# Two-level experts in float32: 20 products over 2x4x3 blocks in place of Strassen's 7 over 2x2x2

## What was changed

The first product of a pair of 128 hidden columns is now made for all 1152 tokens at once: the weights are 2x4 blocks of 128x128, the tokens 4x3 blocks of 128x384, and the result 2x3 blocks, from 20 block products in place of 24. Each of the 20 is three matmuls of 384 columns. The 20 token operands are made once, ahead of the experts (15 of their sums on GpSimd, 4 on VectorE), and stay in SBUF; the 20 weight operands of each pair are 5 plain blocks and 13 sums made by GpSimd (two of the plain ones are used twice), all split in high and low. The products run through four PSUM banks in turn, some of them onto what the bank holds; ScalarE copies five bank states out and VectorE makes twelve additions of a bank to six partial results. The second product takes nine tiles of 128 tokens for each pair, with three banks in turn, and VectorE drains each tile to `acc` once per pair, where before it did so once per two pairs. TensorE alternates: one block product of the next pair, then half a tile (one of two inner blocks) of the present pair. The gate's steps and the normalisation rounds are placed anew in that order. The last tile of the last pair is still made in two halves.

```diff
+SLOTS = [
+    ("c2", 2, 1), ("c0", 0, 1), ("a10", 1, 1), ("d2", 3, 1), ("m", 2, 0), ("a01", 0, 0), ("d3", 1, 0), ("a02", 3, 0),
+    ("b3", 0, 0), ("a11", 2, 0), ("a03", 1, 0), ("t2", 3, 0), ("q", 0, 1), ("a01", 2, 1), ("t3", 1, 0), ("s4", 3, 0),
+    ("b2", 2, 0), ("a11", 0, 0), ("c3", 1, 0), ("all", 3, 0),
+]
+SINGLES = ["a01", "a02", "a03", "a10", "a11"]
+SUMS = ["c0", "c2", "c3", "d2", "d3", "b2", "b3", "q", "m", "s4", "t2", "t3", "all"]
+FLIP = (11, 13, 14, 16, 19)
+COPIES = [(0, "k10"), (1, "n5"), (2, "c11"), (6, "c01"), (17, "c12")]
+ADDS = [
+    (3, "c02", "n5", "+"), (7, "c01", "c01", "r"), (8, "c01", "c01", "+"), (9, "c11", "c11", "-"),
+    (10, "c02", "c02", "r"), (11, "c11", "c11", "-"), (14, "c00", "n5", "r"), (15, "c10", "k10", "+"),
+    (16, "c02", "c02", "-"), (18, "c12", "c12", "-"), (18, "c10", "c10", "-"), (19, "c00", "c00", "-"),
+]
+ADD_AFTER = [("cp", 2), ("cp", 4), ("ad", 2), ("cp", 3), ("ad", 1), ("ad", 4), ("cp", 2), ("cp", 1), ("ad", 5), ("cp", 5),
+             ("ad", 8), ("ad", 7)]
+BANK_READ = {0: ("ad", -3), 1: ("cp", 0), 2: ("ad", -1), 3: ("ad", 0), 4: ("cp", 1), 5: ("cp", 2), 6: ("cp", 3),
+             7: ("ad", 1), 10: ("cp", 4), 11: ("ad", 2), 12: ("ad", 3), 13: ("ad", 4), 14: ("ad", 5), 15: ("ad", 6),
+             18: ("ad", 7), 19: ("ad", 8)}
+RESULTS = ["c01", "c11", "c02", "c12", "c10", "c00"]
+RESULT_ADD = [3, 6, 9, 10, 11, 12]
+TILES = [3, 4, 5, 6, 7, 8, 0, 1, 2]
...
+PAIR_DVE = [
+    ("lo", 3), ("lo", 4), ("drain", 0), ("lo", 5), ("add", 0), ("drain", 1), ("drain", 2), ("add", 1), ("drain", 3),
+    ("add", 2), ("add", 3), ("drain", 4), ("add", 4), ("lo", 0), ("add", 5), ("drain", 5), ("lo", 1), ("drain", 6),
+    ("add", 6), ("add", 7), ("drain", 7), ("add", 8), ("lo", 2), ("drain", 8), ("add", 9), ("add", 10), ("add", 11),
+]
+PAIR_ACT = [
+    ("hi", 3), ("hi", 4), ("cp", 0), ("hi", 5), ("cp", 1), ("cp", 2), ("w2", 0), ("w1", 0), ("cp", 3), ("hi", 0),
+    ("w1", 1), ("hi", 1), ("w1", 2), ("hi", 2), ("cp", 4),
+]
+START_DVE = [
+    ("y", 0), ("y", 1), ("x", 0), ("y", 2), ("y", 3), ("x", 5), ("y", 4), ("y", 5), ("y", 6), ("y", 7), ("sum", 0),
+    ("sum", 1), ("sum", 2), ("sum", 3), ("x", 1), ("x", 3), ("x", 2), ("x", 4), ("x", 6), ("add", 0), ("x", 7),
+    ("x", 8), ("x", 9), ("add", 1), ("add", 2), ("x", 10), ("add", 3), ("x", 11), ("add", 4), ("x", 13), ("add", 5),
+    ("x", 14), ("lo", 0), ("x", 16), ("x", 19), ("lo", 1), ("add", 6), ("add", 7), ("add", 8), ("lo", 2), ("add", 9),
+    ("add", 10), ("add", 11),
+]
...
+        zfh, o = at_("zfh", W20, [P, 2, T], F32R)
+        zfl, o = at_("zfl", o, [P, 2, T], F32R)
...
+            def load_n(m, i, w1, w2):
+
+                if isinstance(m, int) and m < 2:
+                    sp.wait_ge(c1_lo, 4 * SL + 2 * m - 2)
+                    sp.wait_ge(c1_sum, 8 * SL + 4 * m - 4)
+                else:
+                    sp.wait_ge(u_lo, 2 * m - 2)
+                for f in range(2):
+                    sp.dma_start(rcn[i][:, f, :, :], w1[f]).then_inc(ld_n[i], 16)
+                sp.wait_ge(c2_lo, 2 * SL + m - 1)
+                sp.dma_start(rc2[i][:, :, :], w2).then_inc(ld_c2[i], 16)
...
+            def pair_sums(m, i):
+
+                pool.wait_ge(ld_n[i], 16 * (m - i) + 32)
+                if isinstance(m, int) and m < 2:
+                    pool.wait_ge(prod, 7 * (4 * SL - 1 + m))
+                else:
+                    pool.wait_ge(chain, NPROD * m - NPROD)
+                raw, w = rcn[i], w1s[i]
+                at = lambda name: SUMS.index(name)
+                one = lambda name: w[:, at(name), :]
+                two = lambda name: w[:, at(name):at(name) + 2, :]
+                both = lambda a: a.unsqueeze(1).to_broadcast([P, 2, P])
+
+                def put(to, a, b, op, after=0):
+                    if after:
+                        pool.wait_ge(u_sum, 10 * m + after)
+                    pool.tensor_tensor(to, a, b, op).then_inc(u_sum, 1)
+
+                put(two("q"), raw[:, 1, 0:2, :], raw[:, 1, 2:4, :], ALU.add)
+                put(one("c0"), raw[:, 0, 0, :], raw[:, 1, 0, :], ALU.add)
+                put(two("c2"), raw[:, 0, 2:4, :], raw[:, 1, 2:4, :], ALU.add)
+                put(two("d2"), raw[:, 0, 2:4, :], both(raw[:, 1, 0, :]), ALU.subtract)
+                put(two("b2"), raw[:, 0, 2:4, :], both(raw[:, 0, 0, :]), ALU.add)
+                put(one("s4"), one("q"), one("m"), ALU.add, 1)
+                put(one("m"), one("m"), raw[:, 1, 0, :], ALU.add, 6)
+                put(two("t2"), raw[:, 0, 2:4, :], both(one("s4")), ALU.add, 6)
+                put(one("all"), one("b3"), raw[:, 0, 1, :], ALU.add, 5)
+                put(one("all"), one("all"), one("t2"), ALU.add, 9)
+
+            def pair_lo(m, i, sums_):
+
+                if sums_:
+                    pool.wait_ge(u_hi, 3 * m + 3)
+                    pool.tensor_tensor(w1s_l[i][:, :, :], w1s[i][:, :, :], w1s_h[i][:, :, :].bitcast(F32),
+                                       ALU.subtract).then_inc(u_lo, 1)
+                else:
+                    pool.wait_ge(u_hi, 3 * m + 1)
+                    flat = rcn[i][:, :, :, :].rearrange("p f k c -> p (f k) c")
+                    pool.tensor_tensor(w1g_l[i][:, :, :], flat[:, 1:1 + NSING, :], w1g_h[i][:, :, :].bitcast(F32),
+                                       ALU.subtract).then_inc(u_lo, 1)
+
...
+            pair_sums(0, 0)
+            pair_lo(0, 0, False)
+            pair_lo(0, 0, True)
+            pair_sums(1, 1)
+            pool.wait_ge(prod, 7 * 4 * SL)
+            pool.wait_ge(y_drained, Y_FIRST)
+            sub, add = ALU.subtract, ALU.add
+            x_put(1, xt(1, 0), xt(0, 0), sub)
+            x_put(0, xt(2, 0), xt(1, 0), sub)
+            x_put(18, xt(1, 0), xt(3, 0), sub)
+            weights2_lo(0, 0)
+            pool.wait_ge(y_drained, Y_ALL - KT)
+            x_put("q", xt(0, 1), xt(3, 1), sub)
+            x_put("p", xt(2, 0), xt(2, 1), add)
+            x_put(9, xt(3, 1), xt(1, 1), sub)
+            x_put(8, xt(0, 1), xc[:, 1, :], sub, 1)
+            x_put(6, part_t[:, 0, :], xc[:, 1, :], sub, 4)
+            x_put(11, part_t[:, 1, :], xt(1, 0), sub, 5)
+            x_put(4, xc[:, 11, :], xt(3, 1), sub, 9)
+            pool.wait_ge(y_drained, Y_ALL)
+            x_put(10, xt(3, 2), xc[:, 6, :], sub, 8)
+            x_put(14, xc[:, 18, :], xt(3, 2), add, 3)
+            x_put(12, xt(2, 2), xc[:, 14, :], sub, 12)
+            x_put(17, xt(1, 2), xc[:, 14, :], sub, 12)
+            x_put(15, part_t[:, 1, :], xc[:, 14, :], sub, 12)
+            for j in X_POOL:
+                x_low(j)
+            pair_lo(1, 1, False)
+            pair_lo(1, 1, True)
+
+            def period(p, i, final=False, next_=True):
+
+                if final:
+                    return
+                if next_:
+                    pair_sums(p + 2, i)
+                weights2_lo(p + 1, 1 - i)
+                if next_:
+                    pair_lo(p + 2, i, False)
+                    pair_lo(p + 2, i, True)
+
+            for q_ in range(4):
+                period(q_, q_ % 2)
             with pool.Fori(1, E - 1) as e:
-                expert(e, False)
-            expert(E - 1, True)
+                for q_ in range(4):
+                    period(4 * e + q_, q_ % 2)
+            for q_ in range(4):
+                period(NPAIR - 4 + q_, q_ % 2, q_ == 3, q_ < 2)
...
+            def result_hi(r, n):
+
+                act.wait_ge(added, NAD * n + RESULT_ADD[r])
+                if isinstance(n, int) and n == 0:
+                    act.wait_ge(unit_done, 4 * SL)
+                else:
+                    act.wait_ge(tile_ready, NTT * n - NTT + 3 * (r // 2 + 1))
+                act.activation(result_place(RESULTS[r], 0), part[RESULTS[r]][:, :], ACT.Relu).then_inc(r_hi, 1)
...
+            def chain_add(a, n):
+
+                j, to, src, how = ADDS[a]
+                dve.wait_ge(chain, NPROD * n + j + 1)
+                dve.wait_ge(copied if ADD_AFTER[a][0] == "cp" else added, counted(ADD_AFTER[a], n))
+                bank, to, src = CHAIN[SLOTS[j][1]][:, 0:N1], part[to][:, :], part[src][:, :]
+                if how == "-":
+                    dve.scalar_tensor_tensor(out=to, in0=bank, scalar=-1.0, in1=src, op0=ALU.mult, op1=ALU.add)\
+                        .then_inc(added, 1)
...
+            def result_lo(r, n):
+
+                dve.wait_ge(r_hi, NRES * n + r + 1)
+                dve.scalar_tensor_tensor(out=result_place(RESULTS[r], 1), in0=part[RESULTS[r]][:, :], scalar=0.0,
+                                         in1=result_place(RESULTS[r], 0).bitcast(F32), op0=ALU.max, op1=ALU.subtract)\
+                    .then_inc(r_lo, 1)
...
+            def drain_tile(k, p, e, first):
+
+                dve.wait_ge(tile_ready, NTT * p + k + 1)
+                i = TILES[k]
+                here, y = acc[:, i, :], ps_y[:, k % 3, :]
+                if isinstance(p, int) and p == 0:
+                    dve.tensor_copy(here, y).then_inc(tile_drained, 1)
```

(234 more changed lines are left out.)

507 lines of the change are left out of this document (234 added, 273 removed), and 4 rows, old and new, of the table START_ACT.

## The computation

```python
def _moe2_ref(x, w_gate, w1, w2):          # x 1152x512, w1 8x512x1024, w2 8x1024x512
    N, D = x.shape
    E = w_gate.shape[1]
    logits = x @ w_gate
    logits = logits - logits.max()
    P = np.exp(logits)
    for _ in range(8):
        P /= P.sum(1, keepdims=True) + 1e-09
        P /= P.sum(0, keepdims=True) + 1e-09
        P *= N / E
    out = np.zeros((N, D), dtype=np.float32)
    for e in range(E):
        h = np.maximum(x @ w1[e], 0.0)
        ye = h @ w2[e]
        out += P[:, e:e + 1] * ye
    return out
```

## Where the time went without the edit

| quantity | value |
|---|---|
| median of 3 runs | 1104.55 us (1104.35 to 1104.63) |
| profiled execution, its own time | 1104.24 us |
| its span in the trace | 1102.3 us |
| TensorE busy | 1089.1 us, 99% of the span |
| TensorE weight loads busy | 989.2 us, 90% |
| VectorE busy | 797.4 us, 72% |
| GpSimd busy | 513.3 us, 47% |
| ScalarE busy | 496.8 us, 45% |
| granted TensorE clock | 0.998 of full speed |
| chain of waits: share of TensorE | 92% |

### Profiler output for the unedited kernel

The page is one execution under the profiler, slowest core; times in us unless marked ns, Lnnn a source line. Parts: engine busy times, 40 slices in busy tenths (PEclk is TensorE's granted clock), DMA queues, the critical chain, the costliest instruction groups (busy, mean ns, idle before and its releaser), DMA issues.

```text
span 1102.3 us, 19904 instructions
## 1 busy us (share of the span) xinstructions
PE 1089.1 (99%) x6736; PEld 989.2 (90%) x6736; DVE 797.4 (72%) x1386; ACT 496.8 (45%) x1127; POOL 513.3 (47%) x547
## 2 busy tenths in 40 slices
PE   7999999999999999999999999999999999999999
PEld 5888899999997899899899898999999898998997
DVE  6999685556778888776766768667676677768664
ACT  5998765667775233433333333233233232333331
POOL 7888682215358425343443525425343353424420
PEclk9999999999999999999999999999999999999999
DMA  5443001011111120110202111110211101102002
GB/s 120 103 111 91 22 1 59 1 55 60 40 39 39 39 58 20 59 58 20 77 19 57 39 37 57 38 57 19 57 57 36 59 19 57 57 19 62 16 2 86
DMA packets 67706, 52.94 MB, mean 48 GB/s; under 512 B 32576, under 2 KB 56384, under 8 KB 67648
## 3 DMA queue, kind: packets, MB, share of 16 engines
q1 hardware_dynamic: 66448, 51.93, 15.7%
q10 hardware_dynamic: 1200, 0.27, 0.1%
HBM read 49.83 MB, written 2.36 MB: 47 GB/s over the span
## 4 chain that ended last, share of the span: by engine, by line
PE 92%; DVE 2%; issue 2%; ACT 1%; POOL 1%; SPq 1%; DMA 0%; POOLq 0%; ACTq 0%; DVEq 0%
PE ps_y L1845 38%; PE ps_h L1845 29%; PE ps_g L1845 14%; PE ps_o L1845 4%; PE ps_p L1890 2%; PE ps_s L1864 2%; PE ps_o L1903 1%; PE ps_s L1845 1%; PE ps_y L2131 0%; DVE zl L1283 0%; ACT h_work L1088 0%; PE ps_t L1817 0%; POOL h L779 0%; DVE h L1514 0%; PE ps_t L1829 0%
## 5 line engine op out<-in xcount | busy, mean ns | idle before, releaser
L779 POOL TENSOR_TENSOR h<-u,p 128x256 f32<-128x256 f32 (+1 forms) x72 | 64.2, 892 | 438.9 <-DVE u L1480 438.9
L1503 DVE SCALAR_TENSOR_TENSOR zl<-h,zh 128x256 fp32r<-128x256 f32 (+1 forms) x256 | 202.7, 809 | 6.7 <-ACT zh L1071 6.7
L1845 PE MATMUL ps_y<-w2c_h,zh 128*128 128x512 f32 x512 | 199.8, 390 | 0.0
L1845 PE MATMUL ps_y<-w2c_l,zh 128*128 128x512 f32 x512 | 199.2, 389 | 0.0
L1845 PE MATMUL ps_y<-w2c_h,zl 128*128 128x512 f32 x512 | 198.9, 388 | 0.0
L1071 ACT ACTIVATE zh<-h 128x256 fp32r<-128x256 f32 (+1 forms) x256 | 107.0, 441 | 134.1 <-POOL h L779 58.9
L873 ACT ACTIVATE s<-ps_h 128x256 f32<-128x256 f32 (+1 forms) x72 | 29.5, 409 | 290.7 <-PE ps_h L1845 290.7
L772 POOL TENSOR_TENSOR w1c_l<-ws,w1c_h 128x1024 fp32r<-128x1024 f32 x36 | 104.8, 2912 | 53.0 <-ACT w1c_h L873 53.0
L1845 PEld LDWEIGHTS ps_y<-w2c_h,zl 128*128 128x128 f32 x512 | 96.1, 188 | 20.1
L1845 PEld LDWEIGHTS ps_y<-w2c_h,zh 128*128 128x128 f32 x512 | 96.2, 188 | 19.0
L1845 PEld LDWEIGHTS ps_y<-w2c_l,zh 128*128 128x128 f32 x512 | 96.2, 188 | 18.4
(11 more groups left out here) (326 smaller groups left out, 3027.0 us busy)
## 6 DMA issues: line engine op xcount, KB each, us to landing
rc<-in_moe_w_dram SPq DMA_DIRECT2D x64, 512.0 KB, 3.6
q_nat<-in_q_dram SPq DMA_DIRECT2D x16, 128.0 KB, 2.6
v_nat<-in_v_dram SPq DMA_DIRECT2D x16, 128.0 KB, 2.4
raw<-in_moe_w_in_dram SPq DMA_DIRECT2D x8, 256.0 KB, 3.2
raw<-in_moe_w_out_dram SPq DMA_DIRECT2D x8, 256.0 KB, 3.2
rc<-in_moe_w_in_dram SPq DMA_DIRECT2D x4, 512.0 KB, 5.5
rc<-in_moe_w_out_dram SPq DMA_DIRECT2D x4, 512.0 KB, 4.3
out_dram<-acc SPq DMA_DIRECT2D x8, 256.0 KB, 2.0
```

The lines of the kernel that those rows point to most:

```text
L779: pool.tensor_tensor(h22[:, 0:n], u3[:, 0:n], p5[:, 0:n], ALU.add).then_inc(h22_done, 1)
L1503: dve.scalar_tensor_tensor(out=z_place(u, quarter, 1), in0=rows[:, 0:n], scalar=0.0, in1=z_place(u, quarter, 0).bitcast(F32), op0=ALU.max, ...
L1845: last = pe.matmul(dst, a[x], b[y], start=start and i == 0, stop=stop and i == 2)
```

## Timing with the edit

Run time went up by 1.9%.

The changed kernel took 1125.16 us (median of 4 runs, 1124.14 to 1125.93) against 1104.59 us (median of 4 runs, 1104.35 to 1104.66): ratio 1.0187, 95% interval 1.0175 to 1.0200. It is 20.6 us slower.

A forecast was written before the change was run, and what follows sets the result against it. The prediction took TensorE to bound the experts: 25 us saved over 32 pairs, 16 to 20 us lost at the start, small stalls plus 2 to 3 us with the normalisation, giving 1099 us, range 1088 to 1120.

The forecast's parts named there:

- TensorE is the bound: Experts: TensorE is busy without a gap at the full clock; a new pair costs 60 x 0.173 + 54 x 0.2277 us.
- a pair falls from 23.5 to 22.7 us: Pair of hidden blocks: 384-column matmuls at 0.173 us cut TensorE's time, taking off 25 us over 32 pairs.
- the forecast saving: Experts' pairs on TensorE: 25 us off over 32 pairs, before losses at the start.
- the start gives most of it back: Before the first interleaved pair: TensorE's work alone would allow 354 us, so 16 to 20 us are lost.
- GpSimd's list: Start: from 322.3 us GpSimd makes about 16,800 elements per partition, 48 us, holding the first interleaved pair until 370 to 374.
- VectorE, at 87% by the sum: Steady pair: drains 6.7 us, low parts 6.5, additions about 6.6 fill some 87% of 22.7 us; small stalls only.
- 2 to 3 us more where the rounds are: Where the normalisation fills VectorE: stalls of 2 to 3 us more.
- the tightest path: Steady pair: weight sums' low part, 4.7 us, waits for ScalarE's copy, ends about 1 us before the next pair needs it.
- The way in which the time was to end slower: VectorE and GpSimd slow each other, tightest path passes each pair's end by half a microsecond; near 1115 us; slower 0.32.

## Afterwards

### Why the prediction was wrong

The main cause of the 20.6 us: the saving on TensorE is small (13 us, by the traces), and the first 485 us take 33 us longer, since work that the new scheme puts on VectorE and GpSimd is on the path there. The experts' second product starts at 380.82 us in place of 354.67, and the four pairs with the normalisation rounds take 104.2 us in place of 97.3. Two experiments tie about half of the 33 us to that work: with GpSimd's token sums cut short the second product started 9.9 us earlier, and seven of the eight rounds cost 9.2 to 9.7 us in the changed kernel where they cost 1.9 us in the kernel before.

**That TensorE is the bound, and that 60 matmuls of 384 columns replace 84 shorter ones: right.** From 485 us to the end TensorE has no wait in the changed kernel either, and the granted clock is full.

**That a pair falls from 23.5 to 22.7 us, 25 us in all: mis-sized.** The old pair was right (46.96 us for two, in the steady part). The new one takes 23.06 us (715.14 to 738.20). The forecast took 0.2277 us for a matmul of 512 columns from long rows of that kind. In the alternating order of that pair the 512-column matmuls are 0.2322 us apart on average and those of 384 columns 0.1753 in place of 0.173: 54 x 0.0045 + 60 x 0.0023 = 0.38 us per pair, 12 us over the kernel, half of the forecast saving. With both halves of a tile put together, so that the order changes kind half as often, the pair took 22.94 us and the kernel 4.7 us less. So about a third of the shortfall went with half of the changes of kind; the rest wasn't separated.

**That the start gives most of it back, because the first interleaved pair can't start before GpSimd's list ends at 370 to 374 us: right on the list, too small in the size, because the last wait was VectorE's.** GpSimd's last low part ended at 368.84 + 3.86 = 372.7 us. But the first interleaved pair began at 380.2 us, 26 us later than TensorE's work alone would allow (354) and not 16 to 20: at 372.7 us TensorE still had nine block products of the first pair to make, held back by the token low parts that VectorE makes. Two rows of the timeline of the kernel after, first VectorE and then GpSimd, show the last step:

```profile
369.52 3.60 DVE L1805 SCALAR_TENSOR_TENSOR xcl<-xc,xch 128x384 fp32r<-128x384 f32 x1
```

```profile
368.84 3.86 POOL L953 TENSOR_TENSOR w1s_l<-w1s,w1s_h 128x1664 fp32r<-128x1664 f32 x1
```

A VectorE subtraction that takes 0.55 us alone began after GpSimd's long one and ended 0.4 us behind it, and TensorE's twelfth block product, which started at 373.17 us, had waited 3.0 us for it. Eight block products were still to come, the first two of them at half clock. In all TensorE waited 9.1 us for token low parts of VectorE between its first block product and the first interleaved pair, and its granted clock over that stretch was 0.79, where it was 1.00 in the same part of the kernel before. That GpSimd's list is on this path was tested: with VectorE's last drains of the first layer moved ahead of its first token low part the kernel took 1125.3 us, and with GpSimd's fifteen token sums cut from 384 to 24 columns on top of that, 1116.6 us and the first tile 9.9 us earlier. The cut made the sums 12 us shorter, and GpSimd's list ended 8.3 us earlier; part of the gain can come from VectorE, which is held less by shorter GpSimd instructions. How the other 16 us of the later start divide among VectorE, ScalarE's copies and the clock wasn't separated.

The Trainium skill, in SBUF — State Buffer, section "Who interferes with whom", says that a VectorE instruction with two SBUF inputs contends with a GpSimd instruction that reads SBUF, and that the port pair which the two engines share is an exclusive lock. The trace agrees: a VectorE operation on 72 elements with two SBUF inputs, 0.23 us alone, took 3.81 us beside a GpSimd instruction of 3.80 us that began 0.07 us before it, and both ended within 0.1 us.

**That VectorE, at 87% by the sum, has room enough, with 2 to 3 us more where the rounds are: wrong where the rounds are; seven of the eight cost 9.2 to 9.7 us.** In the steady part VectorE was 72% busy (0.735 us for a low part, where the sum had 1.08) and held nothing up. In the four pairs with the rounds it did. Leaving out seven of the eight rounds took 9.7 us from the changed kernel (9.2 with each kernel set against the kernel before of the same set of runs; 9.2 from these four pairs in the trace) and 1.9 us from the kernel before. TensorE's waits in these pairs went from 6.2 to 1.6 us with it, all but 1.8 us of the 6.2 being for an addition that frees a bank. The likely reason, read from the two programs and not tested by itself: the old kernel drained a tile once per two pairs and spread the additions over GpSimd as well; the new one has VectorE drain every pair and make all twelve additions between, so that eight small dependent operations of the rounds in a row (1.9 to 5.5 us with the holds) delay a bank that TensorE waits for. Shortening GpSimd's instructions, so that these small operations take at most 1.3 us and not 3.8, took 4.6 us off the kernel, but only 1.9 us from these four pairs: the holds explain little of their length.

**That the tightest path is the weight sums' low part, and a miss there would cost every pair: didn't happen.** The steady pair has no wait of TensorE. In one steady pair the low part ended at 712.08 us and the next pair's first block product, which needs it, started at 715.14, so there were 3.1 us of room where the forecast had about 1. The way in which the time was to end slower was thus the wrong one, although 1115 us was nearer than the forecast.

Put together, the misses are 8 us at the start (380 in place of 372), 12 us in the pairs, and about 6 us in the rounds. The last comes so: the first four interleaved pairs took 104.35 us (380.20 to 484.55), 12.1 more than at the steady rate of 23.06; the kernel before had 3.4 more than its own steady rate in the same place, which the forecast left as it was, and it allowed 2 to 3 on top. That makes 26 us, as much as lies between 1099 and 1125.

### What to carry to other kernels

A scheme with fewer products has to be priced at the point where the vector engines are fullest, not at their average: here the share of VectorE looked harmless at 72%, and most of the loss was in the 130 us where one-time work (token sums, normalisation) met lists that other engines were waiting for. The longest wait of a profile need not cost anything: the 10 us wait could be taken away and the time stayed. And when two kinds of matmul are interleaved, take the price of one from rows in which they alternate, since a difference of 1 to 2% in each took half of the forecast saving here.

### What the runs showed of the hardware

- A VectorE operation on 9 elements per partition with one tensor input was held too, like the one with two inputs above: 3.72 us for an operation that takes 0.17 us alone, beside a GpSimd instruction that began just before it. Its rows in the kernel after, VectorE and then GpSimd:

```profile
397.14 3.72 DVE L1866 TENSOR_SCALAR sk_row<-sk_row 128x9 f32<-128x9 f32 x1
```

```profile
397.05 3.79 POOL L953 TENSOR_TENSOR w1s_l<-w1s,w1s_h 128x1664 fp32r<-128x1664 f32 x1 [6.64 <-ACT w1s_h L1061]
```

- Behind its waits at the start TensorE ran at the lower of its two clock levels (1.2 and not 2.4 GHz): matmuls of 384 columns were 0.32 us apart and not 0.174. From the kernel after, after a wait of 3.18 us:

```profile
359.96 0.69 PE L2026 MATMUL ps_g<-xch,w1g_h 128*128 128x384 f32 x1 [3.18 <-DVE xcl L1481]
360.45 0.53 PE L2026 MATMUL ps_g<-xcl,w1g_h 128*128 128x384 f32 x1
360.77 0.53 PE L2026 MATMUL ps_g<-xch,w1g_l 128*128 128x384 f32 x1
```

- The Trainium skill, in TensorE: Matmul & The Clock Gate, section "What's actually happening", gives the gate exactly these two levels, and the distances agree with that.
